# Zero products on TensorE ahead of and between the first sums of attention

**Trace summary.** The page is one execution under the profiler, slowest core; times in us unless marked ns, Lnnn a source line. Parts: engine busy times, 40 slices in busy tenths (PEclk is TensorE's granted clock), DMA queues, the critical chain, the costliest instruction groups (busy, mean ns, idle before and its releaser), DMA issues.

```text
span 858.8 us, 12998 instructions
## 1 busy us (share of the span) xinstructions
PE 815.4 (95%) x5084; PEld 728.7 (85%) x5084; DVE 360.2 (42%) x674; ACT 343.0 (40%) x636; POOL 159.5 (19%) x196
## 2 busy tenths in 40 slices
PE   1399999999998899999999999999999999999997
PEld 0278888888897689999998999999999998999997
DVE  1588888889785223333222132132132132132112
ACT  6888988898643021111112222222222222222221
POOL 3011212622404124446200001001001001001001
PEclk9799999999999899999999999999999999999999
DMA  9999798586533778889710001001001001001001
GB/s 170 152 191 258 93 139 119 99 119 85 137 127 123 192 174 259 230 223 227 214 33 1 1 1 37 0 1 37 1 1 38 0 1 37 1 1 38 0 1 39
DMA packets 174997, 77.31 MB, mean 90 GB/s; under 512 B 152424, under 2 KB 168136, under 8 KB 174928
## 3 DMA queue, kind: packets, MB, share of 16 engines
q1 hardware_dynamic: 170000, 60.55, 35.9%
q0 software_dynamic: 4928, 15.84, 6.3%
HBM read 60.81 MB, written 15.59 MB: 89 GB/s over the span
## 4 chain that ended last, share of the span: by engine, by line
PE 90%; DVE 3%; ACT 2%; issue 2%; DMA 2%; POOL 1%; another core or an unknown queue 1%; ACTq 0%; SPq 0%; DVEq 0%; POOLq 0%
PE f_pU L1743 23%; PE f_pO L1749 23%; PE e_pY L1456 8%; PE e_pH L1442 8%; PE sc L549 5%; PE kvp L563 3%; PE yp L581 3%; PE yp L583 3%; PE tq L531 2%; PE sc L599 2%; PE tk L536 2%; PE cs L506 2%; PE cs L519 1%; PE cs L520 1%; DMA ring<-in_a_im 1%
## 5 line engine op out<-in xcount | busy, mean ns | idle before, releaser
L1743 PE MATMUL f_pU<-f_xT,wi 128*128 128x512 f32 x864 | 215.1, 396 | 0.8 <-DVE f_xT L1684 0.8
L1749 PE MATMUL f_pO<-wo,gT 128*128 128x384 f32 x1152 | 213.8, 336 | 0.0
L1749 PEld LDWEIGHTS f_pO<-wo,gT 128*128 128x128 f32 x1152 | 202.6, 188 | 7.5
L1743 PEld LDWEIGHTS f_pU<-f_xT,wi 128*128 128x128 f32 x864 | 161.5, 188 | 32.3 <-DVE f_xT L1684 1.2
L1700 DVE TENSOR_TENSOR gT<-g,gT 128x512 fp32r<-128x512 f32 x96 | 66.5, 692 | 286.5 <-ACT gT L1727 279.4
L1722 ACT ACTIVATE g<-f_pU 128x512 f32<-128x512 f32 x96 | 57.4, 598 | 298.2 <-PE f_pU L1743 298.2
L1690 POOL DMA_INDIRECT out<-o,row_of x24 | 24.1, 1004 | 415.0 <-DVE o L1711 408.6
L1442 PE MATMUL e_pH<-e_xT,ring 128*128 128x224 f32 x384 | 74.3, 353 | 1.8 <-DVE e_xT L1579 1.0
L1442 PEld LDWEIGHTS e_pH<-e_xT,ring 128*128 128x128 f32 x384 | 72.5, 190 | 2.3 <-issue 1.2
L1456 PE MATMUL e_pY<-hT,ring 128*128 128x224 f32 x384 | 74.1, 353 | 0.0
L1456 PEld LDWEIGHTS e_pY<-hT,ring 128*128 128x128 f32 x384 | 72.1, 190 | 0.1
(11 more groups left out here) (180 smaller groups left out, 960.4 us busy)
## 6 DMA issues: line engine op xcount, KB each, us to landing
ring<-in_moe_w SPq DMA_DIRECT2D x16, 1536.0 KB, 10.7
ring<-in_a_re SPq DMA_DIRECT2D x8, 576.0 KB, 8.2
ring<-in_a_im SPq DMA_DIRECT2D x8, 576.0 KB, 8.7
ring<-in_q SPq DMA_DIRECT2D x8, 576.0 KB, 7.7
ring<-in_k SPq DMA_DIRECT2D x8, 576.0 KB, 9.1
vraw<-in_v SPq DMA_DIRECT2D x8, 576.0 KB, 6.0
xs<-zero SPq DMA_DIRECT2D x9, 343.9 KB, 9.1
part<-in_moe_w_in POOLq DMA_DIRECT2D x12, 256.0 KB, 7.1
```

Of the source, the lines that this page charges most:

```text
L1743: mm = pe.matmul(pU[f % 2][:, :], wi[:, pw, c, f * 128:(f + 1) * 128], xT[b % 2][:, px, c, :], start=(k == 1), stop=(k == NK * len(TERMS)))
L1749: mm = pe.matmul(pO[t][:, 0:DM], gT[f % GB][:, pg, t * 128:(t + 1) * 128], wo[:, pw, f, :], start=(f == 0 and k == 0), stop=(f == NF - 1 a ...
```

**Old kernel.**

| | before |
|---|---|
| median of three runs | 860.49 us |
| profiled execution, its own time | 860.59 us |
| its span | 858.8 us |
| TensorE busy | 815.4 us (95%), 5084 matmuls |
| mean granted clock of TensorE, whole span | 0.987 |
| TensorE busy in 10:20, 20:30, 30:40, 40:50, 50:60 us | 2.80, 5.39, 1.40, 8.59, 9.35 us |
| granted clock in the same stretches | 1.00, 0.83, 0.71, 0.78, 1.00 |
| ScalarE busy in the same stretches | 7.95, 7.83, 9.02, 9.88, 7.52 us |
| TensorE busy in 60:260 us | 200.00 of 200 us |

**Reference program.**

```python
scale = np.minimum(mag, 0.999) / (mag + 1e-06)          # mag = |a|
for t in range(S):
    S_re, S_im = ar * S_re - ai * S_im + kv, ar * S_im + ai * S_re
    y[:, :, t] = einsum('bhd,bhde->bhe', q[:, :, t], S_re)
# then, on 3072 tokens of width 384:
y[mask] = gate_w[mask, None] * (relu(xc[mask] @ w1[e]) @ w2[e])   # 8 experts, F = 1024, tokens with x @ w_skip > 0
h = x @ w_in; out = (h * sigmoid(h)) @ w_out                      # d_ff = 2048
```

**Modification.** A product of a 112 x 112 block of zeros with 112 x 256 zeros, written into the bank `yp`, was already issued once before the periods. Now it is put into a helper and issued at three more places, 54 times: 24 at the head of period -2, right behind the first one; 10 in the last step of period -2, between the second and the third piece of `sum_l` of group 0; 20 after the third piece of `sum_phi` of group 0, in the first step of period -1. Nobody reads the result: `outputs` of group 0 writes `yp` anew. No other instruction and no wait is changed.

```diff
-            pe.matmul(yp[0:SUB, 0:PAIRS * C], zero[:, 0:SUB], zero[:, 0:PAIRS * C], start=True, stop=True)
+            def warm(n):
+
+                for _ in range(n):
+                    pe.matmul(yp[0:SUB, 0:PAIRS * C], zero[:, 0:SUB], zero[:, 0:PAIRS * C], start=True, stop=True)
+
             for p in periods():
+                if p == -2:
+                    warm(24)
                 for c in range(NC):
                     n = p * NC + c
                     update(n)
@@ -636,8 +642,12 @@
                     sums(p, c, 1)
                     turn(n + 2)
                     turn_back(n - 1)
+                    if p == -2 and c == NC - 1:
+                        warm(10)
                     sums(p, c, 2)
                     outputs(n)
+                    if p == -1 and c == 0:
+                        warm(20)
```

**After the run.** The edit hardly moved the run time (-0.2%).

| | before | after |
|---|---|---|
| median | 860.20 us (22 runs) | 858.41 us (22 runs) |
| lowest, highest | 858.80, 861.38 us | 857.31, 860.24 us |
| ratio, 95% interval | | 0.998 (0.9974 to 0.9986) |
| span of the profiled execution | 858.8 us | 856.1 us |
| TensorE busy | 815.4 us, 5084 matmuls | 834.7 us, 5190 matmuls |

The kernel became 1.8 us (0.2%) faster; the interval of the ratio stands for 1.2 to 2.2 us. One execution of the experiments, with the last twenty products alone, took 1393 us at a mean granted clock of 0.563 and counts in no ratio or interval.

A forecast was written before the change was run, and what follows sets the result against it. TensorE, without a gap from 60 us on, was taken to bound the kernel, so what reaches that point earlier ends it earlier. 0.8 + 0.33 = 1.1 us; 860.49 - 1.1 = 859.4 us, range 858.3 to 860.3.

The forecast's parts named there:

- The clock rises under zeros and is held: TensorE before 41.4 us: zero products raise the clock and hold it across short gaps; 256 columns cost 0.87 us slow, 0.44 fast.
- They delay nothing: Added products fit TensorE's idle time: 24 before the sum at 17.20, ten (4.4 us) before the third, twenty (8.8 us) before transposes.
- The strongest way to the slower side: Head of kernel: clock stays low under zeros, 24 take 21 us, ScalarE reads near 26.1; about 863.6 us; 7% slower by over 0.2%.
- First gain: Third decay sum, for which ScalarE waits 1.04 us: at full speed it lands 0.8 us earlier, and everything behind follows.
- Second gain: Transposes and sums from 41.4 to 45.3 us halve, but ScalarE has no gap; only 0.33 us of more than one kept.
- The sum: Whole kernel: 0.8 + 0.33 = 1.1 us saved, 860.49 - 1.1 = 859.4 us.
- VectorE's gain after 41.4 us: Transposes to scaling of group 1: kept whole, it was the condition for over 0.2% faster; chance 25%.

**Why the prediction was right, and by how much its size was off.**

**The measured outcome and its main cause.** The kernel went from 860.20 to 858.41 us (ratio 0.998, 0.9974 to 0.9986). The main cause is that TensorE, which ran at half speed (1.2 GHz) in its first short bursts, now meets them at full speed (2.4 GHz). The third decay sum, on which ScalarE waits, takes 0.88 instead of 1.62 us. The stretch from the first transposes to VectorE's scaling of the second group takes 7.36 or 7.37 us in each of the nine traces that held the last twenty products, and 7.60 to 8.51 us in the five that did not. The added products compute nothing that is used. Taking them out in parts shows both gains: with the twenty alone the kernel took 859.53 us, with one, seven and twenty 858.48 us, and without the ten 859.23 us.

**The clock rises under zeros and is held: right.** I had said that 24 products would end before the sum at 17.2 us, that ten would bridge the gap before the third sum and twenty the ten idle microseconds before the transposes. They ended at 16.6, 23.1 and 39.3 us, 0.6, 0.9 and 1.4 us ahead. The last twenty took 8.80 us, 0.44 us each, as estimated for full speed; the 24 took 12.3 to 13.7 us in the seven traces that have them, where 24 slow ones would take 21 us by my estimate from the slow sums. With the ten taken out the clock fell in a gap of 5.25 us, the third sum took 1.62 us again, and the kernel 859.23 us. The 24, on the other hand, turned out not to be needed: with one product at the head, seven in place of ten, and the twenty, the kernel took 858.48 us.

**They delay nothing: right, and with little to spare.** The strongest way to the slower side was a clock that does not rise under zeros, so that the 24 end near 24 us. That did not happen. I had priced it at 3.1 us, the delay of ScalarE's first reader, and that price was too low: with 44 products at the head in place of 24 the first reader was 2.6 us late, but the ten products follow before the third sum, which was read 6.3 us late, and the kernel took 864.13 us.

**First gain, 0.8 us at the third sum: right.** ScalarE read it at 24.93 instead of 25.66 us, 0.73 us earlier, and the first transposes followed 0.71 us earlier.

**Second gain, 0.33 us at the transposes: the term that was mis-sized.** I took the slow groups behind the first transposes from one trace and concluded that ScalarE's last decay, which ended 0.33 us before VectorE's scaling, would cap the gain. For that execution it holds: 0.24 us were kept (7.60 less 7.36), and the scaling now starts 0.10 us after that decay. But the moment at which the clock returns differs between executions of one kernel: in the five traces without the twenty it returned 3.1 to 5.0 us after the first transpose began. The kernel before, run again, had it at 46.5 instead of 44.5 us, its scores took 1.92 instead of 1.08 us, and 8.51 us passed to the scaling. There VectorE waited for TensorE, and so did ScalarE (0.42 and 0.17 us), whose list the prediction took to have no gap. The five traces give 7.60, 7.77, 7.84, 8.07 and 8.51 us, a mean of 7.96, so the mean gain is 0.60 us and not 0.33. The one trace that I read was the mildest of the five.

**The sum.** 0.72 + 0.60 = 1.3 us are shown by start times in the traces; 1.8 us were measured, with an interval of 1.2 to 2.2 us. The other 0.5 us are not shown to be real, and if they are, their cause stays open. A candidate is the second fall of the clock, at the end of attention. Of the 34 executions of the changed kernel the eight with a mean granted clock of 0.998 or more took 857.6 us at the median and the 21 with 0.996 or less 858.9. In the traces, from the last rank sums into the bank `cs` to the first token transposes 14.6 to 14.8 us pass in the seven where the last rank product ran at full speed (0.39 us), and 15.3 to 15.8 us in the seven where it took 0.50 to 0.60 us. Of the kernels that leave the wait for the last ranks as it was, four of seven traces with the twenty products are of the faster kind and none of four without them. That points to the change, but eleven traces are too few to settle it.

**What the two traces alone would have told.** Their spans differ by 2.7 us. One microsecond of that was lost by the profiled execution of the kernel before at 268 to 270 us; none of the other thirteen traces lost it. A further part lies behind 272 us, where the same kernel varies by about 1 us.

**The range and the chances.** 859.4 us was predicted, 858.41 measured, inside 858.3 to 860.3 but near its lower end. Of the 1.0 us between them 0.3 us is the starting point: I counted from 860.49 us, the median of three runs, and 22 runs gave 860.20. The ratio came out at the border of 0.2%. For more than that I had asked that VectorE's gain after 41.4 us be kept whole; the late return of the clock is the case that comes nearest to it (1.15 us of gain).

**What to carry to other kernels.**

Where a slow stretch of TensorE lies under short bursts that others wait for, read several executions before pricing it: its length is not a constant of the kernel. Filler products paid here where they ended just before the work they were meant to speed up (0.9 and 1.4 us ahead): one gap of 5.25 us undid 24 products, and twenty surplus ones cost 5.7 us. Removing one slow stretch can move it on: with more fillers at the end of attention the kernel took 859.49 instead of 858.40 us (and 861.06 instead of 860.44 us on the kernel before, which is not clear of noise), and in the trace the clock fell some seven to nine microseconds later, under products on the path.

**What the runs showed of the hardware.**

- The granted clock of the windows reads 1.00 from 0 to 24 us in the kernel before, while the four records at 17.20 took 2.93 us, twice what they take after (1.56). In a second trace of that kernel it reads 1.00 up to 36 us, although a sum at 25.52 us took 1.49 us. Up to the first fall that the profile records, durations tell the speed and the granted clock does not.
- A fall needs no long gap before it. In the changed kernel the clock fell shortly before 279 us, behind gaps of 0.5, 0.4 and 1.4 us; with the last of them filled it stayed up there in all three traces, although a gap of 1.4 us stood before the first transposes at 40.70 us too and did no harm.
- Where the clock fell at 285 to 290 us, 18 expert products took 8.73, 9.54 or 9.93 us instead of 7.05, in 4 of 14 traces; two of these were with the added fillers at the end of attention.
